# A fused attention and expert kernel: old-state products and u sums as 64x64 tiles of the array, state sums as column tiles a chunk ahead, state ageing on TensorE

### Which function is being tuned?

```python
# attention: B, H, S, D = 4, 8, 768, 48
state = zeros(B, H, D, D)
for t in range(S):
    cur = einsum('bhd,bhe->bhde', u[None] * kt, vt)
    y[:, :, t] = einsum('bhd,bhde->bhe', rt, state + cur)
    state = w[None, :, :, None] * state + einsum('bhd,bhe->bhde', kt, vt)
# experts: x is y as [3072, 384]; 8 experts of width 1024, one per token
logits = x @ w_gate; expert_idx = argmax(logits)
out[mask] = gate_w[mask, None] * (relu(x[mask] @ w1[e]) @ w2[e])
# dense: [3072, 384] @ [384, 2048], elu, @ [2048, 384]
```

### What does the change do?

`old` and `own_sum` used weights of 128 rows by 128 columns, filled up with zeros for the part between the two heads of a pair. Each becomes eight products of 48x48 weights, each in one quarter (64x64) of the array. For this the eight heads of the result are put in another order (`HEADS`), and the gate weights and the first expert matrix are reordered on the host to match. The state sums become eight products of 48 columns, one head each, in column tiles, issued one chunk earlier. The ageing of the state becomes a product with a diagonal matrix of the decay that adds into the same PSUM region, and ScalarE copies the sum into `state`, in place of VectorE's addition. `heads` is cut into 64x64 tiles as well. At the first chunk of a batch, `old` is left out, since the state is zero there, and so is the clearing of the state. The values get three buffers instead of two and are loaded earlier. VectorE's order in a chunk is different, and the PSUM banks are laid out anew.

```diff
...
+HEADS = [2 * (2 * (q % 2) + (j + q // 2) % 2) + q // 2 for q in range(G) for j in range(2)]
+VS = 3
...
-        bank = [ctx.enter_context(nc.psum_tensor(f"bank{i}", [P, 512], F32)) for i in range(8)]
+        banks = [ctx.enter_context(nc.psum_tensor(f"bank{i}", [P, 2, 512], F32)) for i in range(4)]
+        bank = [banks[i // 2][:, i % 2, :] for i in range(8)]
         def view(b, n, lo=0):
             return bank[b][:, lo:lo + n]
         ps_s = [view(i, 512).rearrange("p (g t) -> p g t", g=G) for i in range(2)]
-        ps_y = view(2, 512).rearrange("p (g t) -> p g t", g=G)
-        pw = view(3, 512).rearrange("p (g t) -> p g t", g=G)
-        ps_c = view(4, 512).rearrange("p (g t) -> p g t", g=G)
-        ps_m = view(5, D).rearrange("p (g a d) -> p g a d", g=G, a=2)
-        ps_r = view(7, NC * E).rearrange("p (n e) -> p n e", e=E)
-        l_max = view(7, NC, NC * E)
-        best = view(7, NC, NC * E + NC)
-        rev_e = view(7, E, NC * E + 2 * NC)
-        counts = view(7, E, P)
-        ps_x = view(6, G * (2 * DH + E)).rearrange("p (g d) -> p g d", g=G)
+        ps_y = [view(2 + i, G // 2 * C).rearrange("p (g t) -> p g t", t=C) for i in range(2)]
+        both_y = banks[1][:, :, 0:G // 2 * C]
+        pw = view(4, 512).rearrange("p (g t) -> p g t", g=G)
+        ps_x = view(5, G * (2 * DH + E)).rearrange("p (g d) -> p g d", g=G)
+        ps_r = view(5, NC * E, G * (2 * DH + E)).rearrange("p (n e) -> p n e", e=E)
+        counts = view(5, E, G * (2 * DH + E) + NC * E)
+        ps_c = [view(6 + i, G // 2 * C).rearrange("p (g t) -> p g t", t=C) for i in range(2)]
+        both_c = banks[3][:, :, 0:G // 2 * C]
+        ps_m = [view(6 + i, G * DH, G // 2 * C).rearrange("p (g d) -> p g d", g=G) for i in range(2)]
...
+        def sums(n):
+            return (NC - 1) * (n // NC) + n % NC
...
+            def load_v(n):
+                if n >= VS:
+                    sp.wait_ge(s.y_psum, n - VS + 1)
+                sp.dma_start(v_in[n % VS][:, :], vn[n]).then_inc(s.v_in_s[n % VS], 16)
...
+            def keys(n):
+                k = sums(n)
+                pool.wait_ge(s.kn_in_s[k % 2], 16 * (k // 2) + 16)
+                if k > 1:
+                    pool.wait_ge(s.sums_done, k - 1)
+                pool.tensor_tensor(kn_s[k % 2][:, :].rearrange("p (h d) -> p h d", h=H), kn_in[k % 2][:, :].rearrange("p (h d) -> p h d", h=H),
                                    pw_kn[:, :, :, 0:DH].rearrange("p g a d -> p (g a) d"), ALU.mult).then_inc(s.kn_done, 1)
...
+            pool.tensor_tensor(ageing[:, :, :], ident_d[:, :].unsqueeze(1).to_broadcast([P, G, DH]),
+                               decay[:, :].unsqueeze(2).to_broadcast([P, G, DH]), ALU.mult).then_inc(s.ageing_ok, 1)
...
-            def next_state(b, c):
-                n = NC * b + c
-                new = state[(c + 1) % 2]
-                dve.wait_ge(s.old_done, n + 1)
-                if c < NC - 1:
-                    dve.wait_ge(s.aged_ok, (NC - 1) * b + c + 1)
-                for half in range(2):
-                    rows = slice(64 * half, 64 * half + DH)
-                    if c < NC - 1:
-                        dve.tensor_tensor(new[rows, :, half, 0:DH], ps_m[rows, :, half, :], aged[rows, :, half, :], ALU.add).then_inc(s.state_done, 1)
-                    else:
-                        dve.memset(new[rows, :, half, 0:DH], 0.0).then_inc(s.state_done, 1)
...
             def batch(b, fresh, last):
                 for c in range(NC):
                     n = NC * b + c
-                    if not (last and c == NC - 1) and not (fresh and c == 0):
-                        scale(n + 1, (NC // 2) * b + (c + 1) // 2, (c + 1) % 2, False)
-                    mask(n, c % 2, fresh and c < 2)
-                    if not (fresh and c == 0):
-                        next_state(b, c)
-                    if not (fresh and c == 0):
-                        logits(n - 1, (c - 1) % NC)
+                    mask(n)
+                    if n == 0:
+                        dve.wait_ge(s.table_T, 1)
+                        dve.tensor_copy(pw_kn[:, :, :, :].rearrange("p g a d -> p (g a d)"), bank[5]).then_inc(s.tables_ready, 1)
+                    own_term(n)
                     if c == 0 and not fresh:
+                        logits(n - 1, NC - 1)
                         choose(n - 1, 0, NC, b - 1)
                     if last and c == LAST:
+                        logits(n - 1, c - 1)
                         choose(n - 1, 0, LAST, b)
-                    own_term(n, (NC // 2) * b + c // 2, c % 2)
+                    if not (last and c == NC - 1):
+                        scale(n + 1)
+                    if c and not (last and c == LAST):
+                        logits(n - 1, c - 1)
+                    x_columns(n)
                     if c == 0 and not fresh:
                         place(0, NC, b - 1, b - 1, b > 2)
                     if last and c == LAST:
                         place(0, LAST, b, b, True)
-                    x_columns(n, c % 2, fresh and c < 2)
                     if n == FIRST:
                         pick_first()
-                    if fresh and c == 0:
-                        next_state(b, c)
-
-            scale(0, 0, 0, True)
...
-            def age(b, c):
-
-                n = NC * b + c
-                if c or not isinstance(b, int) or b:
-                    act.wait_ge(s.state_done, 2 * n)
-                for g in range(G):
-                    last = act.activation(aged[:, g, :, :], state[c % 2][:, g, :, 0:DH], ACT.Copy, scale=decay[:, g:g + 1])
-                last.then_inc(s.aged_ok, 1)
+            def keep_state(n):
+                act.wait_ge(s.sums_done, sums(n) + 1)
+                for half in range(2):
+                    rows = slice(64 * half, 64 * half + DH)
+                    act.activation(state[(n + 1) % 2][rows, :, :], ps_m[half][rows, :, :], ACT.Copy).then_inc(s.state_done, 1)
...
+            act.activation(spread_u[:, :, :], u_in[:, :].unsqueeze(2).to_broadcast([P, G, DH]), ACT.Copy).then_inc(s.u_ok, 1)
...
+            def tiles():
+                for p in range(G // 2):
+                    for j in range(2):
+                        for half in (j, 1 - j):
+                            yield 2 * p + (half + j) % 2, half, p, slice(64 * half, 64 * half + DH), slice(64 * j, 64 * j + DH)
+            def heads(n):
+                slot = n % 2
                 pe.wait_ge(s.scaled, 2 * n + 2)
...
+                if n:
                     pe.wait_ge(s.masked, 2 * n)
+                for g in range(G):
+                    for j in range(2):
+                        for half in range(2):
+                            rows, cols = slice(64 * half, 64 * half + DH), slice(64 * j, 64 * j + 64)
+                            last = pe.matmul(ps_s[half][cols, g, :], k_s[slot][rows, g, cols], r_s[slot][rows, g, :], start=True, stop=True)
+                last.then_inc(s.scored, 1)
+            def own_sum(n):
+                slot = n % 2
+                if n:
+                    pe.wait_ge(s.own_done, n)
+                    if n % NC < NC - 1:
+                        pe.wait_ge(s.state_done, 2 * sums(n) + 2)
+                else:
+                    pe.wait_ge(s.u_ok, 1)
+                    pe.wait_ge(s.zeroed, 2)
+                pe.wait_ge(s.rk_done, n + 1)
+                for g, half, p, rows, cols in tiles():
+                    last = pe.matmul(ps_c[half][cols, p, :], spread_u[rows, g, :], rk[slot][rows, g, :], start=True, stop=True)
+                last.then_inc(s.own_psum, 1)
+            def new_sums(n):
+                k = sums(n)
+                pe.wait_ge(s.v_in_s[n % VS], 16 * (n // VS) + 16)
+                pe.wait_ge(s.kn_done, k + 1)
+                pe.wait_ge(s.own_done, max(n, 1))
+                if k:
+                    pe.wait_ge(s.state_done, 2 * k)
+                for g in range(G):
+                    for half in range(2):
+                        cols = slice(DH * (2 * g + half), DH * (2 * g + half) + DH)
+                        last = pe.matmul(ps_m[half][64 * half:64 * half + DH, g, :], kn_s[k % 2][:, cols], v_in[n % VS][:, cols],
+                                         start=(g == 0), stop=True, skip_group_check=True)
+                if n % NC == 0:
+                    last.then_inc(s.sums_done, 1)
+            def old_sums(n):
+                if n == 1:
+                    pe.wait_ge(s.ageing_ok, 1)
+                pe.wait_ge(s.state_done, 2 * sums(n))
                 for g in range(G):
                     for half in range(2):
                         rows = slice(64 * half, 64 * half + DH)
...
+                        last = pe.matmul(ps_m[half][rows, g, :], ageing[rows, g, :], state[n % 2][rows, g, :],
+                                         start=False, stop=True, skip_group_check=True)
+                last.then_inc(s.sums_done, 1)
+            def old(n):
+                pe.wait_ge(s.state_done, 2 * sums(n))
```

(136 more changed lines are left out.)

175 lines of the change are left out of this document (81 added, 94 removed).

### What does the profiler show before the change?

One profiled execution on the slowest core, in us unless ns is written; L12 is line 12 of the kernel. 1 busy time (PEld: TensorE's weight loads), 2 busy tenths in 40 slices (PEclk: granted clock), 3 DMA queues, 4 the chain that ended last, 5 costly groups with the idle time before them and its releaser, 6 DMA issues.

```text
span 883.5 us, 16856 instructions
## 1 busy us (share of the span) xinstructions
PE 851.1 (96%) x5278; PEld 770.7 (87%) x5278; DVE 407.1 (46%) x827; ACT 247.3 (28%) x514; POOL 405.3 (46%) x315
## 2 busy tenths in 40 slices
PE   5999999799999999999999999999999999999996
PEld 5988888689999999999988998899998899998895
DVE  7888778634543543534335553333332333332221
ACT  2332323121212212221223442223322223232221
POOL 7677887307576644538002233423433422433433
PEclk9999999999999999999999999999999999999999
DMA  6978797363535325163121000100100100000100
GB/s 179 245 227 234 190 254 208 124 209 108 188 109 188 120 105 188 44 252 117 41 60 46 19 19 10 46 19 10 46 18 1 47 24 0 36 0 0 37 1 36
DMA packets 48991, 83.96 MB, mean 95 GB/s; under 512 B 6816, under 2 KB 27040, under 8 KB 48544
## 3 DMA queue, kind: packets, MB, share of 16 engines
q1 hardware_dynamic: 35808, 60.59, 23.0%
q10 hardware_dynamic: 10048, 13.04, 4.6%
q0 software_dynamic: 3072, 9.46, 2.9%
HBM read 65.92 MB, written 17.15 MB: 94 GB/s over the span
## 4 chain that ended last, share of the span: by engine, by line
PE 78%; issue 12%; POOL 4%; DVE 2%; DMA 2%; SPq 1%; POOLq 0%; another core or an unknown queue 0%; ACT 0%; DVEq 0%
PE bank L1484 10%; PE bank L1486 10%; PE bank L1485 10%; PE bank L1596 6%; PE bank L1597 6%; PE bank L1598 6%; PE bank L1615 5%; PE bank L1616 5%; PE bank L1617 5%; PE bank L1509 3%; PE bank L1404 2%; PE bank L1415 2%; PE bank L1370 2%; POOL glo L724 2%; PE bank L1429 2%
## 5 line engine op out<-in xcount | busy, mean ns | idle before, releaser
L724 POOL TENSOR_TENSOR glo<-gf,ghi 128x512 fp32r<-128x512 f32 x96 | 123.7, 1289 | 304.0 <-ACT ghi L1313 303.9
L1094 DVE TENSOR_SCALAR he<-he 128x512 f32<-128x512 f32 x96 | 41.0, 427 | 240.8 <-ACT he L1331 240.7
L1331 ACT ACTIVATE he<-bank 128x512 f32<-128x512 f32 x96 | 57.5, 599 | 253.2 <-PE bank L1598 253.2
L1615 PE MATMUL bank<-wout_hi,ghi 128*128 128x384 f32 x376 | 125.8, 335 | 0.3 <-issue 0.3
L1617 PE MATMUL bank<-wout_hi,glo 128*128 128x384 f32 x376 | 125.8, 335 | 0.0
L1616 PE MATMUL bank<-wout_lo,ghi 128*128 128x384 f32 x376 | 125.8, 335 | 0.0
L1596 PE MATMUL bank<-x2hi,win_hi 128*128 128x512 f32 x288 | 115.5, 401 | 0.0
L1597 PE MATMUL bank<-x2lo,win_hi 128*128 128x512 f32 x288 | 114.1, 396 | 0.0
L1598 PE MATMUL bank<-x2hi,win_lo 128*128 128x512 f32 x288 | 113.5, 394 | 0.0
L1484 PE MATMUL bank<-w_sb,hThi 128*128 x248 | 86.6, 349 | 3.0 <-DVE hTlo L956 1.8
L1486 PE MATMUL bank<-w_sb,hTlo 128*128 x248 | 83.8, 338 | 0.0
(11 more groups left out here) (228 smaller groups left out, 1506.1 us busy)
## 6 DMA issues: line engine op xcount, KB each, us to landing
w_raw_up<-w SPq DMA_DIRECT2D x12, 768.0 KB, 5.9
w_raw_down<-w SPq DMA_DIRECT2D x12, 768.0 KB, 6.8
w_raw<-w SPq DMA_DIRECT2D x24, 256.0 KB
y_rows<-ye ACTq DMA_DIRECT2D x31, 192.5 KB, 2.5
xg<-x_sorted ACTq DMA_DIRECT2D x30, 193.0 KB, 2.9
k_in<-kT SPq DMA_DIRECT2D x48, 96.0 KB
r_in<-rT SPq DMA_DIRECT2D x48, 96.0 KB
kn_in<-kn SPq DMA_DIRECT2D x24, 192.0 KB
```

The source lines that it names most:

```text
L724: pool.tensor_tensor(glo[f % GS][:, :], gf[f % 2][:, :], ghi[f % GS][:, :].bitcast(F32), ALU.subtract).then_inc(s.g_lo, 1)
L1331: act.activation(he[f % 2][:, :], bank[1 + f % 2][:, :], ACT.Exp).then_inc(s.exp_done, 1)
L1615: pe.matmul(to, ghi[f % GS][:, rows], wout_hi[:, f, :], start=(f == 0), stop=False)
```

### What were the times without the change?

| what | before |
| --- | --- |
| median of 3 runs | 881.72 us (880.06 to 884.86) |
| span of the profiled execution | 883.5 us |
| TensorE busy in the whole span | 851.1 us (96%) |
| from 13 to 160 us (the chunks): TensorE busy | 137.41 of 147.00 us |
| the same stretch: VectorE, GpSimd, ScalarE busy | 117.15, 113.26, 48.46 us |
| the same stretch: DMA share, rate | 0.79, 220 GB/s |
| from 160 to 883.5 us (experts, dense): TensorE busy | 708.47 of 723.50 us |
| the same stretch: DMA share, rate | 0.21, 68 GB/s |
| from 40 to 150 us: waits of TensorE for the values to land | 3.2 us in 2 waits |

### What was expected?

TensorE was taken to bound the chunks and the stages behind; chunks falling from 5.75 to 5.2 to 5.3 us give back 12 us, earlier values half a microsecond: 881.7 - 12.5 is about 869 us, range 860 to 880 us.

### What happened to the run time?

Run time stayed within half a per cent, up by 0.39%.

| | median | runs |
| --- | --- | --- |
| before | 881.85 us | 12, 880.01 to 884.86 |
| changed | 885.08 us | 12, 879.78 to 891.18 |

The ratio of changed to before is 1.0039, with a 95% interval of 1.0022 to 1.0056. The change made the kernel slower by 0.4%, where 869 us was forecast.

What follows compares the result with a forecast made beforehand.

Steps and rivals of the forecast that it cites:

- a saving of 0.85 us of product time a chunk: TensorE in the chunks: needs about 4.9 us a chunk instead of 5.75, or 20 us over 24 chunks.
- four quarter tiles overlapping: `old` and `own_sum` on TensorE: if four quarters overlap, they fall from 0.92 and 0.91 to about 0.5 us each.
- The half microsecond for the earlier values: Values loaded earlier: half a microsecond more gained, on top of 12 us from the chunks.
- the step from the chunk to the sum: Over 24 chunks: what a chunk saves reaches the end; a chunk of 5.2 to 5.3 us gives back 12 us.
- 0.35 us for lateness: In each chunk: not all the gain shows, so 5.2 to 5.3 us is counted where TensorE needs about 4.9.
- ScalarE between the sums and the next products: In the chunks: ScalarE, which waits for weights, now stands before the next `old`; a reason for less gain, not sized separately.
- the DMA: Loads in the chunks: DMA share stood at 0.84, and a faster chunk asks for the same bytes in less time.
- The named way to a slower kernel: Chunks: no four-way overlap, `heads` some 1.5 us, state copy delays u sum; 0.3 us longer, about 888 us; slower 0.07.

### Why was the prediction wrong?

The forecast was 869 us, from a saving of 0.85 us of product time a chunk of which about half a microsecond would show. The kernel took 885.08 us, 0.4% more than the 881.85 us before. Below, a batch has six chunks; "the boundary chunks" are the first of the second, third and fourth batch and the last but one of all, in which the experts of the tokens behind are chosen, and their times are from one profiled execution each.

**The main cause.** At the batch boundaries the change put TensorE behind two waits of the kernel's own making, and TensorE ran at half speed for a time behind them. VectorE made the expert choice of the last batch before it scaled the next chunk's r and k, and the ranks on TensorE stood ahead of the next scores; and ScalarE copied the state out of PSUM only after it had waited for a piece of expert weights. The four chunks at a boundary took 38.9 us in place of 29.1, and the three behind them 23.4 in place of 17.3. That is 15.9 us, against 14.6 us gained in the other fifteen. Experiments that took the waits away one by one, and then together, show it. Scaling ahead of the choice, with the ranks behind the next scores, brought 879.80 us; with the weights also split a chunk later 877.47 us; with the choice's scratch tiles in PSUM as well 874.76 us, 10.3 us below the changed kernel and 0.8% below the kernel before (ratio 0.9888 to 0.9944). The scratch tiles alone gave nothing (886.05 us).

**Right: the products.** The forecast had four quarter tiles overlapping, `old` and `own_sum` at 0.5 us each, the state sums at 0.5, the ageing at 0.45, and TensorE at 4.9 us a chunk. They measured 0.44, 0.44, 0.36 and 0.44 us, and an undisturbed chunk 4.69 us. `heads`, forecast to stay near 1.1 us, fell to 0.89 us, and `rows_logits`, taken as unchanged, rose from 0.87 to 1.07 us. The half microsecond for the earlier values was right in its cause: TensorE had waited 3.2 us for values from 40 to 150 us, and no such wait shows any more. The Trainium skill ("TensorE: Matmul & The Clock Gate", "Part 3: Packing small matmuls — row/col tiling") says that small products at different tile positions run concurrently in the array, with little added for each; the trace agrees, with sixteen instructions in 0.44 us where eight full ones took 0.92 us.

**Wrong: the step from the chunk to the sum.** The forecast took one undisturbed chunk, added 0.35 us for lateness and multiplied by 24. The mean of the 22 chunks read is 136.6 / 22 = 6.2 us, against the 5.2 to 5.3 us forecast, so lateness came to 1.5 us a chunk and not 0.35. The kernel before had a mean of 135.3 / 22 = 6.15 us, not the 5.75 us of its undisturbed chunk, so nothing was saved. The chunks at a boundary are another kind, with 8.3 to 11.3 us each in the changed kernel, and the diff showed it: in VectorE's batch loop the choice stood ahead of the scaling of the next chunk, which it had not before.

**Wrong in size: ScalarE between the sums and the next products.** The forecast named it as a reason for not expecting the whole gain, and it shared the 0.35 us a chunk with GpSimd and the loads. In the changed kernel ScalarE waited 50.8 us for weights between 20 and 150 us, in 18 waits, where it had waited 24.9 us; ageing had the same place on ScalarE before, but nothing that TensorE needed so soon. The u sum waited 5.5 us for it in three waits of 1.69, 1.00 and 2.83 us; right behind the first and the third, TensorE was at half speed. Splitting the weights a chunk later took the time to 881.37 us.

**Missing: the clock.** Nothing in the forecast priced it, although the kernel before had shown it once: from 108 to 112 us its granted clock was 0.57, after a stretch of 4 us in which TensorE was busy 2.13 us. In the changed kernel it was 0.68 from 44 to 48 us, after TensorE had been busy 2.37 us of 4, and 0.66 from 52 to 62 us, after it had been busy 7.88 us of 12: it ran at the lower level of 1.2 GHz for part of that, and the scores took 1.83 us in place of 0.89. The Trainium skill ("TensorE: Matmul & The Clock Gate", "What's actually happening") describes a gate that lets the clock run at 1.2 GHz when idle and at 2.4 GHz when busy. The trace agrees with the halving; but TensorE was not idle before the clock fell at 44 to 48 us, its longest gap there being 1.69 us.

**Right as a doubt, too small for the main cause: the DMA.** The forecast held back some 8 us for GpSimd, the loads and ScalarE together. With an eighth of the weight bytes from the fifth piece on, the DMA share in the chunks fell from 0.76 to 0.67 and the changed kernel took 882.9 us (ratio 0.9995 in place of 1.0039), the kernel before 881.84 us (0.9984). So the weight bytes cost the changed kernel 0.4%, and the kernel before 0.2%: they matter, but with fewer bytes the change still gave no gain. With the boundary waits removed, the same cut brought 870.54 us in place of 874.76, and the two intervals (0.9864 to 0.9903, 0.9888 to 0.9944) overlap, so the bytes' share there is likely and not shown. The loads of keys, r, k and values stayed in every run.

**The named way to a slower kernel** had three parts: small tiles that would not overlap, `heads` at 1.5 us, and the copy of the state holding up the u sum, for about 888 us. The first two did not happen. The third did, with 5.5 us in three waits. That its 888 us lies near the 885.08 us measured is luck: the longer products that it counted on did not come, and the choice ahead of the scaling and the clock were not in it.

**A further stop, read from the traces and not tested.** Once in the run, in chunks 13 and 14 (counted from 0), GpSimd picks the first expert in some thirty small instructions. In the kernel before they ran from 89.45 to 96.71 us, the next keys were scaled by 99.58 us, and the sums that need them began at 100.27 us without waiting. In the changed kernel the state sums come a chunk earlier, so they wait for these keys. The timeline of the kernel with the three changes above together, 874.76 us (first and last instruction of the pick, the keys, the sums):

```profile
85.02 0.24 POOL L677 TENSOR_SCALAR pull<-most 128x1 f32<-128x1 f32 x1
92.08 0.19 POOL L706 TENSOR_TENSOR row_step<-row_step,first_mul 128x1 f32<-128x1 f32 x1
94.13 1.01 POOL L606 TENSOR_TENSOR kn_s<-kn_in,pw_kn 128x384 f32<-128x384 f32 x1
95.24 0.56 PE L1427 MATMUL bank<-v_in,kn_s 128*48 128x48 f32 x16 [1.68 <-issue]
```

TensorE stood 1.68 us, until the keys were scaled, and ran chunk 15 at a granted clock of 0.55 to 0.60 (7.9 us, where an undisturbed one takes 4.7). The same wait was 1.66 us in the changed kernel, 5.04 us with the scratch tiles alone in PSUM, 4.35 us with the later split alone, 3.15 us with filler products in TensorE's idle time and 3.63 us with the order alone. A good part of what each single change won at the boundaries was lost again in these chunks: chunks 14 and 15 took 12.4 us in the changed kernel and 19.1, 18.1, 17.0 and 17.4 us in these four. Chunk 13 of the kernel with the three changes (9.4 us) ran at half speed too, behind a wait of 1.78 us for keys that landed late.

**What stays open** is how much of the loss is the clock and how much the stops. With products that nobody reads put into TensorE's idle time at the boundaries, the clock stayed at 1.00 from 40 to 62 us and the kernel took 886.06 us, no less than without. Two of the three chunks behind a boundary fell from 7.9 and 7.7 to 5.5 and 5.1 us, but the fifteen others took 80.8 us in place of 74.3, and 4.6 us of that rise lie in chunks 14 and 15. That a stop lets the loads catch up, so that either one hides the other, would fit this and the runs with fewer bytes; it is not shown, and no run had both the filler and fewer bytes. Nor did a run move the first expert's pick.

### What carries over to other kernels?

Price each kind of period for itself: where a loop has a special iteration every sixth time, read the order of work on every engine in that iteration in the diff, since here the gain of the plain ones was lost there. When a product is issued a period earlier, look up what its inputs wait for in every period, the rare ones too. When a copy out of PSUM moves to an engine, look at what that engine waits for just ahead of it, not at how busy it is. And where TensorE is busy nearly all the time, count what a stop of one to three microseconds costs behind it as well, in the group durations at the lower clock.

### What did the runs show of the hardware?

An operation of VectorE on 32 elements a partition took 3.06 us. The change moved the choice's scratch tiles from PSUM to SBUF, and with two operands in SBUF `below_max` took 0.79, 1.68 and 2.17 us on 48 elements and 3.06 us on 32, at the four boundary chunks, in place of 0.2. The timeline of the changed kernel, VectorE and then GpSimd:

```profile
47.24 0.79 DVE L860 TENSOR_TENSOR below_max<-lgt,l_max 128x48 f32<-128x48 f32 x1
48.06 1.20 DVE L862 SCALAR_TENSOR_TENSOR cand<-below_max,rev_in 128x48 f32<-128x48 f32 x1
49.29 0.20 DVE L865 TENSOR_REDUCE best<-cand 128x6 f32<-128x48 f32 x1
49.53 0.95 DVE L867 TENSOR_TENSOR hot<-cand,best 128x48 bf16<-128x48 f32 x1
```

```profile
46.96 1.00 POOL L598 TENSOR_TENSOR kn_s<-kn_in,pw_kn 128x384 f32<-128x384 f32 x1
47.91 1.28 POOL L591 TENSOR_TENSOR rk<-r_in,k_in 128x512 f32<-128x512 f32 x1
49.15 1.27 POOL L618 TENSOR_TENSOR w_sb<-w_raw,w_sb 128x512 fp32r<-128x512 f32 x1
```

Each of the three long ones ends within 0.1 us of the end of GpSimd's instruction that was running (48.03 and 47.96, 49.26 and 49.19, 50.48 and 50.42), and the reduction, with one operand, took 0.20 us in the middle of it. The one of 3.06 us (147.94 to 151.00) outlasted two of GpSimd's in a row, which ended at 149.72 and 150.94. With one operand of each back in PSUM they took 0.20 us again. The Trainium skill ("SBUF — State Buffer", "Who interferes with whom") says that a VectorE instruction with two SBUF inputs contends with a GpSimd instruction that reads SBUF, and calls the shared pair of ports an exclusive lock. The trace agrees.

TensorE's small tiles cost less here than the instruction count suggests: `heads` in 32 instructions on quarters took 0.89 us, in 16 on halves 1.09 us.
